# Attention and two feed-forward layers in one kernel: the second unit's tokens and the first values loaded in thirds, two scalings and one conversion placed later

**Profile.** The page is one execution under the profiler, slowest core; times in us unless marked ns, Lnnn a source line. Parts: engine busy times, 40 slices in busy tenths (PEclk is TensorE's granted clock), DMA queues, the critical chain, the costliest instruction groups (busy, mean ns, idle before and its releaser), DMA issues.

```text
span 925.1 us, 15692 instructions
## 1 busy us (share of the span) xinstructions
PE 907.5 (98%) x5458; PEld 889.3 (96%) x5458; DVE 713.4 (77%) x1348; ACT 507.3 (55%) x972; POOL 718.1 (78%) x891
## 2 busy tenths in 40 slices
PE   7999988999999999999999999999999999999998
PEld 6888887999999999999999999999999999999998
DVE  6899988788898888788888787866677756565655
ACT  4778755444544444444444456656665657565643
POOL 1565688899999999999999968785878776857661
PEclk9999999999999999999999999999999999999999
DMA  6554302222222222222222212131224222232211
GB/s 183 181 156 155 103 8 85 58 67 65 86 54 72 74 69 75 71 67 72 69 69 69 69 51 86 49 89 47 80 58 146 60 79 59 73 133 69 68 47 69
DMA packets 39536, 74.94 MB, mean 81 GB/s; under 512 B 4513, under 2 KB 6433, under 8 KB 39457
## 3 DMA queue, kind: packets, MB, share of 16 engines
q1 hardware_dynamic: 38944, 73.46, 27.0%
q10 hardware_dynamic: 512, 0.48, 0.2%
HBM read 69.20 MB, written 4.72 MB: 80 GB/s over the span
## 4 chain that ended last, share of the span: by engine, by line
PE 90%; DVE 4%; POOL 2%; issue 2%; DMA 1%; ACT 1%; SPq 0%; DVEq 0%; POOLq 0%; ACTq 0%
PE bank L615 82%; PE bank L535 3%; PE bank L559 2%; PE bank L547 1%; DMA k_sb<-kT 1%; DVE rowmax L950 1%; PE bank L532 1%; POOL sq L450 1%; DVE acc L979 1%; PE bank L570 1%; POOL xa_lo L467 1%; DMA raw_w<-weights 0%; PE bank L587 0%; DVE o_sb L970 0%; PE bank L580 0%
## 5 line engine op out<-in xcount | busy, mean ns | idle before, releaser
L615 PE MATMUL bank<-xa_hi,w_hi 128*128 128x384 f32 x728 | 245.3, 337 | 5.7 <-DVE gated L1095 2.3
L615 PE MATMUL bank<-xa_hi,w_lo 128*128 128x384 f32 x728 | 244.1, 335 | 0.0
L615 PE MATMUL bank<-xa_lo,w_hi 128*128 128x384 f32 x728 | 244.0, 335 | 0.0
L615 PE MATMUL bank<-h_hi,w2o_hi 128*128 128x384 f32 x672 | 224.9, 335 | 0.1
L615 PE MATMUL bank<-h_hi,w2o_lo 128*128 128x384 f32 x672 | 224.5, 334 | 0.0
L615 PE MATMUL bank<-h_lo,w2o_hi 128*128 128x384 f32 x672 | 224.5, 334 | 0.0
L397 POOL TENSOR_TENSOR w2o_lo<-raw_w,w2o_hi 128x256 fp32r<-128x256 f32 x168 | 139.3, 852 | 107.1 <-ACT w2o_hi L794 107.1
L397 POOL TENSOR_TENSOR w_lo<-s_raw,w_hi 128x256 fp32r<-128x256 f32 x240 | 187.7, 811 | 2.8 <-ACT w_hi L806 2.8
L1082 DVE TENSOR_TENSOR acc<-bank,acc 128x384 f32<-128x384 f32 x288 | 157.2, 552 | 38.6 <-PE bank L615 37.3
L397 POOL TENSOR_TENSOR w_lo<-raw_w,w_hi 128x256 fp32r<-128x256 f32 x156 | 127.3, 841 | 24.6 <-ACT w_hi L802 24.6
L615 PEld LDWEIGHTS bank<-xa_hi,w_hi 128*128 128x128 f32 x728 | 137.2, 188 | 9.2 <-issue 4.5
(11 more groups left out here) (82 smaller groups left out, 1540.5 us busy)
## 6 DMA issues: line engine op xcount, KB each, us to landing
raw_w<-weights SPq DMA_DIRECT2D x204, 256.0 KB, 2.7
q_sb<-qT SPq DMA_DIRECT2D x15, 288.0 KB, 3.1
k_sb<-kT SPq DMA_DIRECT2D x30, 144.0 KB, 3.6
v_sb<-v_local SPq DMA_DIRECT2D x8, 390.0 KB, 4.6
out<-acc SPq DMA_DIRECT2D x2, 1536.0 KB, 6.3
v_sb<-v_strided SPq DMA_DIRECT2D x8, 325.0 KB, 4.2
out<-acc SPq DMA_DIRECT2D x2, 384.0 KB, 2.5
out<-acc SPq DMA_DIRECT2D x4, 192.0 KB, 1.9
```

The costliest lines, as they stand in the source:

```text
L615: mm = nc.tensor.matmul(ps[:, 0:width], w[:, col:col + P], x, start=(first and p == 0), stop=(last and p == 2), skip_group_check=True)
```

**Old kernel.**

| | before |
|---|---|
| median of 3 runs | 924.75 us (924.11 to 924.86) |
| the profiled execution's own time | 926.93 us |
| its span in the profile | 925.1 us |
| TensorE matmul busy | 907.5 us (98%) |
| VectorE busy | 713.4 us (77%) |
| ScalarE busy | 507.3 us (55%) |
| GpSimd busy | 718.1 us (78%) |
| mean granted clock of TensorE | 0.998 |

**Computes.**

```python
def _attn_ref(q, k, v):                       # [4, 8, 576, 64]
    scores = scale * np.matmul(q, k.transpose(0, 1, 3, 2))
    scores = np.where(masks[None, :, :, :], scores, -1000000000.0)
    scores = scores - np.max(scores, axis=-1, keepdims=True)
    attn = np.exp(scores)
    attn = attn / (np.sum(attn, axis=-1, keepdims=True) + 1e-09)
    return np.matmul(attn, v).astype(np.float32)

def _moe_ref(x, w_gate, w_val, w_out, rms_g): # x [2304, 512], d_ff 1536
    rms = np.sqrt(np.mean(x * x, axis=-1, keepdims=True) + 1e-06)
    xn = x / rms * rms_g
    g = xn @ w_gate
    silu = g * (1.0 / (1.0 + np.exp(-g)))
    return (silu * (xn @ w_val) @ w_out).astype(np.float32)

def _moe2_ref(x, w_in, w_out):                # d_ff 2048
    r = np.maximum(x @ w_in, 0.0)
    return (r * r @ w_out).astype(np.float32)
```

**Change tried.** The first third of the values of unit 0 and the first third (192 columns) of the queries and keys of unit 1 get transfers and semaphores of their own (`values_in`, `second_in`), and these stand ahead of the rest; group 3 waits only for the thirds, group 4 for the rest. The scalings of tiles 2 and 3 of the first batch move from steps 24 and 25 to steps 30 and 31. The two parts of operand B21, which reads these tiles, move from step 27 to 35 on ScalarE and from 28 to 36 on GpSimd, and ScalarE's wait ahead of B11 is for two tiles instead of four. The scalings of the other batches stay where they were.

```diff
-HIGH_STEP = {26: B11, 27: B21, 38: B22, 40: T1, 41: T3, 45: T2, 48: T4}
-LOW_STEP = {27: B11, 28: B21, 38: B22, 40: T1, 42: T3, 45: T2, 48: T4}
+HIGH_STEP = {26: B11, 35: B21, 38: B22, 40: T1, 41: T3, 45: T2, 48: T4}
+LOW_STEP = {27: B11, 36: B21, 38: B22, 40: T1, 42: T3, 45: T2, 48: T4}
...
+SCALE_STEP = {23: (0, (0, 1)), 30: (0, (2,)), 31: (0, (3,)), 35: (1, (0, 1)), 36: (1, (2,)), 37: (1, (3,)),
+              47: (2, (0, 1)), 48: (2, (2,)), 49: (2, (3,))}
...
-            sp.dma_start(v_sb[:, 0, :], v_local[0]).then_inc(v_in[0], 16)
-            load_qk(1, 1)
+            head, tail = slice(0, 4 * VW), slice(4 * VW, VMAX)
+            sp.dma_start(v_sb[:, 0, head], v_local[0, :, head]).then_inc(values_in, 16)
+            sp.dma_start(q_sb[:, 1, begin], qT[1, :, begin]).then_inc(second_in, 16)
+            sp.dma_start(k_sb[0:D, 1, 0, begin], kT[1, 0:D, begin]).then_inc(second_in, 16)
+            sp.dma_start(k_sb[D:P, 1, 1, begin], kT[1, D:P, begin]).then_inc(second_in, 16)
+            sp.dma_start(v_sb[:, 0, tail], v_local[0, :, tail]).then_inc(v_in[0], 16)
+            sp.dma_start(q_sb[:, 1, rest], qT[1, :, rest]).then_inc(q_in[1], 16)
+            sp.dma_start(k_sb[0:D, 1, 0, rest], kT[1, 0:D, rest]).then_inc(k_in[1], 16)
+            sp.dma_start(k_sb[D:P, 1, 1, rest], kT[1, D:P, rest]).then_inc(k_in[1], 16)
             sp.dma_start(v_sb[:, 1, :], v_local[1]).then_inc(v_in[1], 16)
...
-                begins = isinstance(batch, int) and batch == 0 and g.u == 0
+                begins = batch == 0 and g.u < 2
                 if begins and g.i == 0:
-                    pe.wait_ge(first_in, 48)
+                    pe.wait_ge(second_in if g.u else first_in, 48)
...
-                pe.wait_ge(v_in[g.slot], 16 * arrivals)
+                if n == 0:
+                    pe.wait_ge(values_in, 16)
+                else:
+                    pe.wait_ge(v_in[g.slot], 16 * arrivals)
...
-                    act.wait_ge(normed, KC * (1 if e in (B11, B21) else 2))
+                    act.wait_ge(normed, {B11: 2, B21: KC}.get(e, 2 * KC))
...
             def scale_step(t):
-                b, k = divmod(t - GROUPS - R_SCALE, GROUPS)
-                if b >= 0 and k < KC - 1:
-                    scale_batch(b, (0, 1) if k == 0 else (k + 1,))
+                if t in SCALE_STEP:
+                    scale_batch(*SCALE_STEP[t])
```

More of the change, by code:

```diff
@@ L134 @@
 LAG_T, LAG_PV, LAG_X = 2, 3, 4
-R_SSQ, R_SPREAD, R_SCALE = 7, 9, 11
+R_SSQ, R_SPREAD = 7, 9
 ATTENTION = B * GROUPS
@@ L211, in build @@
         strided_in = sem("strided_in")
+        second_in = sem("second_in")
+        values_in = sem("values_in")
         consts_in = sem("consts_in")
```

**Outcome.** About level: a run takes 0.19% less time than it did.

The changed kernel takes 923.12 us (median of 20 runs, 922.30 to 924.95), the kernel before 924.68 us (20 runs beside them, 924.01 to 926.74). The ratio is 0.9981 with a 95% interval of 0.9975 to 0.9987: 0.19% faster, or 1.2 to 2.3 us.

A forecast was written before the change was run, and what follows sets the result against it. In the first 100 us TensorE was taken as busy nearly throughout, waiting for first transfers and for VectorE at batch ends. 924.75 - 1.4 - 1.0 + 0.4 = 922.75 us; predicted 922.8, range 921.4 to 924.4.

The forecast's parts named there:

- The loads: At the start, group 3's scores wait 1.78 us for the second unit's keys; thirds sent first were to save 1.4 us.
- the return at group 4: One step after group 3, the remaining two thirds and four more issues were to bring back 0.3 to 0.4 us of wait.
- The two moved scalings: VectorE scalings of 1.27 and 0.81 us at 63 and 66 us; moving them out was to save TensorE 1.0 us.
- TensorE's missing work between 60 and 70 us: TensorE lacks 1.09 us of work in this stretch, taken as the most that moving the scalings could free.
- The later scaling ahead of `diag`: At step 31 a scaling of about 0.8 us stands ahead of the matrix diag; charged as a 0.4 us loss.
- the conversion of B21 costs nothing: The moved conversion of this operand was to fall into idle time of ScalarE and GpSimd, at no cost.

**Why the forecast was right in its sum, and wrong in its terms.**

**The main cause** of the measured outcome is the earlier start. Group 3 (groups count from 0) is the first of the second unit, and its scores need only a third of the second unit's tokens; with those thirds sent first it starts at 10.54 us instead of 12.20. With the loads changed alone the kernel took 923.49 us against 924.80 (ratio 0.9983, 0.9974 to 0.9992), and in its trace TensorE is 1.7 us ahead at group 3 and still 1.7 us ahead at 141 us. With the scalings and the conversion moved alone it took 924.31 us (0.9986 to 1.0004).

**The loads, forecast as 1.4 us, gave 1.66.** The forecast had group 3 start near 10.4 us and 0.3 to 0.4 us of its wait come back at group 4. The mechanism was right, and 10.54 us was close. The step that failed is the return at group 4: its remaining two thirds were there in time, and it started a step of 2.07 us after group 3 without a wait, four more issues notwithstanding. What holds group 3 now is VectorE, which is through with group 1 only then, and group 1 waits for its own transfer. In all six traced kernels with thirds group 3 began 2.84 to 2.85 us after group 1, at 10.44 to 10.91 us. In the two without it began at 12.20 and 11.93, which is 4.45 and 3.51 us after group 1. From these two traces the thirds would save 1.60 and 0.66 us: an estimate, which says that the gain of one execution depends on when group 1's transfer lands.

**The two moved scalings, forecast to free at most 1.0 us, freed 1.51** (the scores of step 28 start 3.17 us earlier than before, less the 1.66 of the start). The forecast took TensorE's missing work between 60 and 70 us, 1.09 us, as the most that could be won. The step that failed is to take idle time for the whole loss, as busy spans of overlapping matmuls hid the rest. The starts of the scores of steps 25 to 28 tell it, in before:

```profile
61.40 0.38 PE L532 MATMUL bank<-mask_sb 96*96 96x512 bf16 x1
...
63.71 0.38 PE L532 MATMUL bank<-mask_sb 96*96 96x512 bf16 x1
...
66.77 0.38 PE L532 MATMUL bank<-mask_sb 96*96 96x512 bf16 x1
...
69.25 0.38 PE L532 MATMUL bank<-mask_sb 96*96 96x512 bf16 x1
```

and in after:

```profile
59.75 0.38 PE L543 MATMUL bank<-mask_sb 96*96 96x512 bf16 x1
...
62.05 0.38 PE L543 MATMUL bank<-mask_sb 96*96 96x512 bf16 x1
...
63.94 0.38 PE L543 MATMUL bank<-mask_sb 96*96 96x512 bf16 x1
...
66.08 0.38 PE L543 MATMUL bank<-mask_sb 96*96 96x512 bf16 x1
```

Three steps took 7.85 us before and 6.33 after, 1.52 less. The windows of just these steps show where it lay, in before and then in after (stretch, length, busy us and instructions of PE, PEld, DVE, ACT, POOL, clock, DMA share, GB/s):

```profile
61.40:69.25 7.85, 6.76 (x53) 5.58 (x53) 7.54 (x18) 3.53 (x9) 7.69 (x10) 1.00 0.54 150
```

```profile
59.75:66.08 6.33, 6.33 (x53) 5.43 (x53) 6.02 (x16) 4.05 (x9) 6.17 (x10) 1.00 0.45 134
```

In before 1.09 us were idle, and the same 53 matmuls were busy for 6.76 us instead of 6.33: another 0.43 us of delay inside what counts as busy. The moved conversion has no part in this, since in before ScalarE came to B21 only at 71.54 us and GpSimd after that.

**The later scaling ahead of `diag`, forecast to cost 0.4 us, cost 0.86** (TensorE is 3.17 us ahead of before at step 28, still 3.17 at step 33, and 2.31 at step 34). The step that failed is to price it by the 0.43 us that TensorE had waited for `diag` in the batch before. VectorE had next to nothing to absorb the scaling of 0.81 us that stands in step 31. With both scalings one step earlier `rinv_better` began 0.59 us earlier once the start is taken off, though `diag` then took 1.25 us and step 34 came only 0.18 us earlier. The other moved scaling, in step 30, cost nothing. How long the small operations behind it take depends on GpSimd beside them: `rinv_better`, 96 by 6 elements, took 0.64 us while GpSimd converted output weights (79.06 to 80.47 us) and ended with it, at 80.48. With that conversion moved two steps later it took 0.16 us, and step 34 came 0.54 us earlier. In the kernel before, the same conversion met `diag` instead, which took 1.17 us where it takes 0.76. The terms nearly add up: 0.81 us of scaling, 0.48 more of `rinv_better` and 0.41 less of `diag` are 0.88 us.

**That the conversion of B21 costs nothing, as it falls into idle time, did not hold as stated.** TensorE loses another 0.27 us of its lead between steps 34 and 39. The traces show a scaling of 1.08 us there instead of 0.81, and GpSimd's squares, held back by the conversion, beside it. In after GpSimd reads:

```profile
87.84 2.24 POOL L478 TENSOR_TENSOR xa_lo<-acc,xa_hi 128x384 fp32r<-128x384 f32 x2 [2.39 <-ACT xa_hi L847]
90.05 1.80 POOL L454 TENSOR_TENSOR sq<-acc 128x288 f32<-128x288 f32 x2
```

The squares start at 90.05, before the scaling at 90.25, and both are long. That the conversion's place matters is shown in a trace: two steps earlier it met the pair of scalings (1.99 us for 1.53), step 39 came 0.58 us later than in the changed kernel once the start is taken off, and the kernel took 923.92 us. That this very scaling is long because of these squares is argued from the rows alone.

The Trainium skill's page SBUF — State Buffer, section "Who interferes with whom", has a rule for this: "A DVE instruction with two SBUF inputs contends with a GpSimd instruction that reads SBUF", and whichever issues first keeps the other waiting. Most rows agree. Scaling, `rinv_better` and `diag` all have two such inputs; where GpSimd had begun first VectorE's operation was the long one (0.64, 1.08, 1.19 us). Where the scaling began first, at 73.87 us in the changed kernel, it took 0.80 us, and GpSimd's squares behind it took 1.86 us where they take 1.29 undisturbed:

```profile
73.96 1.86 POOL L454 TENSOR_TENSOR sq<-acc 128x288 f32<-128x288 f32 x2 [0.28 <-PE bank L594]
```

Two scalings don't fit a full wait. They began 0.13 and 0.16 us before the recorded end of a pair of GpSimd's squares (at 91.27 us with the output weights later, at 92.56 us in the kernel before) and took 0.81 us all the same. The traces don't say why.

**The sum.** Traced: 1.66 + 1.51 - 0.86 - 0.27 = 2.04 us, and 2.06 us is what the trace has at 141 us. Forecast: 1.4 + 1.0 - 0.4 = 2.0. The four errors (+0.26, +0.51, -0.46, -0.27) cancel to 0.04 us, and that is luck: each of them missed by a quarter of a microsecond or more. The medians differ by 1.56 us, whose interval of 1.2 to 2.3 us holds both. At 0.19% the change also lies just within 0.2%, to which the forecast gave a chance of 0.40, and not beyond it on the faster side, to which it gave 0.55. Of the half microsecond between traced and median gain, 0.43 us is that the traced execution of the changed kernel took 922.69 us, which is that much below its median. Why executions differ so stays open. The start of group 3 differs by 0.3 to 0.5 us between the traces of either order, which would be enough, but these few traces don't settle it.

**What to carry to other kernels.**

Where the first steps wait for transfers, look up which part of each transfer the waiting step reads, and send that part first; such a gain reaches the end if later work is released by earlier work, and it did here, unchanged over 130 us. Then ask what holds that step next: here it was the transfer of an earlier group, by way of VectorE. Work moved off a busy engine is paid for again where it lands: price it there by the next wait of the bottleneck engine, and look at what GpSimd does in the same microsecond. Measure loss by the distance between starts of the same instruction in successive steps, not by idle time, since overlapping matmuls look busy while they lose (0.43 of 1.52 us here).

**What was unexpected of the hardware.**

- A VectorE operation with two operands in SBUF can be four times as long beside a GpSimd operation: 0.16 against 0.64 us for 96 by 6 elements. Two scalings that take 1.53 us took 1.99 and 2.72 us in the two kernels that put GpSimd's work beside them.
- TensorE's clock at the hand-over to the feed-forward layers, near 147 us. TensorE waits there for ScalarE's copy of a product. In the traces of before, of the moves alone and of the later output weights this wait reads 1.82, 1.82 and 1.85 us, and two stretches of 5 us at or behind it show a mean granted clock of 0.69 to 0.97. In the other five traces it reads 1.35 to 1.41 us and the clock stays at 1.00. In the trace of before the fall comes only after a second wait, of 1.55 us, and there the starts of matmuls lie 0.32 us apart instead of 0.17: the lower level, 1.2 GHz, where the rest of the trace has 2.4:

```profile
147.35 0.44 PE L615 MATMUL bank<-xa_hi,w_hi 128*128 128x384 f32 x1 [1.82 <-ACT p_sb L856]
...
152.32 0.41 PE L615 MATMUL bank<-xa_hi,w_hi 128*128 128x384 f32 x1 [1.55 <-DVE gated L1095]
...
154.69 0.53 PE L615 MATMUL bank<-xa_hi,w_hi 128*128 128x384 f32 x1
155.01 0.53 PE L615 MATMUL bank<-xa_lo,w_hi 128*128 128x384 f32 x1
```

What makes that wait one or the other was not tried.
